# Squared activations streamed from the last column to the first in the second matmul of an MoE kernel

**Trace summary.** How to read it: one execution, slowest core, us unless ns; L and a number is a source line. 1 busy time by engine, 2 the same in 40 slices (tenths; PEclk the granted TensorE clock), 3 DMA queues, 4 the chain that set the end, 5 groups by cost and what they waited for, 6 DMA issues and landing times.

```text
span 1160.8 us, 16369 instructions
## 1 busy us (share of the span) xinstructions
PE 1156.9 (100%) x6089; PEld 961.5 (83%) x6089; DVE 750.6 (65%) x1107; ACT 516.1 (44%) x896; POOL 103.3 (9%) x146
## 2 busy tenths in 40 slices
PE   9999999999999999999999999999999999999999
PEld 7878878788887878878889988888888888888888
DVE  6887777584856758476544656875686568654562
ACT  5785555454545545454443422352245224522242
POOL 0002112121211212021000000000000000000000
PEclk9999999999999999999999999999999999999999
DMA  9799964544543453442213168466846674655354
GB/s 335 242 352 297 312 224 154 171 145 160 167 161 119 132 202 127 145 158 96 82 46 145 72 238 304 158 220 240 305 151 235 241 305 152 231 197 209 154 218 163
DMA packets 66397, 225.22 MB, mean 194 GB/s; under 512 B 6816, under 2 KB 10400, under 8 KB 58144
## 3 DMA queue, kind: packets, MB, share of 16 engines
q1 hardware_dynamic: 51184, 171.46, 41.5%
q0 software_dynamic: 15152, 52.96, 13.4%
HBM read 162.53 MB, written 61.87 MB: 193 GB/s over the span
## 4 chain that ended last, share of the span: by engine, by line
PE 100%; DVE 0%; issue 0%
PE ps_y L867 56%; PE ps_h L867 29%; PE ps_t L867 10%; PE ps_y L944 1%; PE ps_t L914 1%; PE ps_t L890 1%; PE ps_t L904 1%; PE ps_y L959 1%; PE ps_t L944 0%; PE ps_h L944 0%; PE ps_y L924 0%; PE ps_y L1000 0%; DVE stT L1864 0%; DVE v_hi L1526 0%
## 5 line engine op out<-in xcount | busy, mean ns | idle before, releaser
L867 PE MATMUL ps_y<-v_hi,X_hi 128*128 128x512 f32 (+1 forms) x572 | 218.0, 381 | 0.0
L867 PE MATMUL ps_y<-v_lo,X_hi 128*128 128x512 f32 (+1 forms) x572 | 215.7, 377 | 0.0
L867 PE MATMUL ps_y<-v_hi,X_lo 128*128 128x512 f32 (+1 forms) x572 | 215.7, 377 | 0.0
L1529 DVE TENSOR_TENSOR t<-t 128x512 f32<-128x512 f32 (+1 forms) x144 | 95.2, 661 | 133.6 <-ACT t L1323 133.6
L1323 ACT ACTIVATE t<-ps_h 128x512 f32<-128x512 f32 (+1 forms) x144 | 82.6, 573 | 172.8 <-PE ps_h L867 172.1
L867 PE MATMUL ps_y<-X_hi,s_odd 128*128 128x512 f32 x448 | 140.6, 389 | 0.0
L1227 ACT CAST v_hi<-t 128x512 fp32r<-128x512 f32 (+1 forms) x144 | 86.2, 599 | 107.9 <-DVE t L1529 103.3
L1529 DVE TENSOR_TENSOR v_lo<-t,v_hi 128x512 fp32r<-128x512 f32 (+1 forms) x144 | 95.5, 663 | 54.0 <-ACT v_hi L1227 42.4
L867 PEld LDWEIGHTS ps_y<-v_hi,X_hi 128*128 128x128 f32 x572 | 107.4, 188 | 26.0 <-issue 6.3
L867 PEld LDWEIGHTS ps_y<-v_hi,X_lo 128*128 128x128 f32 x572 | 107.4, 188 | 20.1
L867 PEld LDWEIGHTS ps_y<-v_lo,X_hi 128*128 128x128 f32 x572 | 107.4, 188 | 19.0
(11 more groups left out here) (274 smaller groups left out, 2092.5 us busy)
## 6 DMA issues: line engine op xcount, KB each, us to landing
top<-s_scratch SPq DMA_DIRECT2D x16, 1792.0 KB, 7.2
s_odd<-s_scratch SPq DMA_DIRECT2D x16, 1792.0 KB, 7.3
GA<-w_scratch SPq DMA_DIRECT2D x19, 1024.0 KB, 5.0
raw<-g_scratch SPq DMA_DIRECT2D x64, 256.0 KB
GB<-w_scratch SPq DMA_DIRECT2D x9, 1024.0 KB, 7.1
x_f<-in_x_T SPq DMA_DIRECT2D x32, 256.0 KB, 4.6
raw<-in_moe_w_in SPq DMA_DIRECT2D x32, 256.0 KB
x_t<-in_x_tok SPq DMA_DIRECT2D x8, 1024.0 KB, 5.7
```

What stands on the lines that cost most here:

```text
L867: mm = nc.tensor.matmul(dst, w, m, start=first and n == 0, stop=last and n == 2, skip_group_check=onto)
L1529: return nc.vector.tensor_tensor(dst, a, b, op)
```

**Starting point.**

| what | value |
|---|---|
| median of 3 runs | 1162.33 us (1161.7 to 1163.19) |
| the profiled execution's own time | 1162.6 us |
| span of its profile | 1160.8 us |
| busy: PE, weight loads | 1156.9 us (100%), 961.5 us (83%) |
| busy: DVE, ACT, POOL | 750.6 us (65%), 516.1 us (44%), 103.3 us (9%) |
| matmuls | 6089 |
| DMA | 225.22 MB, mean 194 GB/s |

**Task.**

```python
# attention: x (8, 8, 512, 64), state (8, 8, 32, 64), both directions, softmax in each
...
return np.concatenate([xread, sread], axis=2)         # 544 rows a batch
# then, on 4352 tokens of width 512:
h = np.maximum(x @ w_in, 0.0)                         # 512 -> 2048
x = h * h @ w_out                                     # 2048 -> 512, here called y
a = x @ w1; b = x @ w2                                # 512 -> 1024
out = (a * b @ w3) @ w_out2                           # 1024 -> 1024 -> 512
```

**Change tried.** The matmuls that make ps_y for a tile of 512 tokens read the columns of v_hi and v_lo from the last to the first: a step of -1 along the row. The 256-token tile reads them as before. Column c of each batch's ps_y thus holds token 511 - c, and so do all that follows it and the output; the host turns the token order of the eight batches round after the launch.

```diff
+        def y_cols(n):
+
+            return slice(None, None, -1) if n == C else v_cols(n)
...
                         w, moving = ((X_hi, v_hi), (X_lo, v_hi), (X_hi, v_lo))[m]
-                        last = nc.tensor.matmul(ps_y[:, o, :], w[:, 0, cols], moving[:, 0, :], start=m == 0,
+                        last = nc.tensor.matmul(ps_y[:, o, :], w[:, 0, cols], moving[:, 0, ::-1], start=m == 0,
                                                 stop=False)
...
                     last = product(ps_y[:, o, 0:n], X_hi[:, f, cols], X_lo[:, f, cols],
-                                   v_hi[:, f % 4, v_cols(n)], v_lo[:, f % 4, v_cols(n)], f == 0, f == KF - 1)
+                                   v_hi[:, f % 4, y_cols(n)], v_lo[:, f % 4, y_cols(n)], f == 0, f == KF - 1)
...
-    main = out[:n_main].reshape(nb, s // lanes, lanes, d_out).transpose(0, 2, 1, 3).reshape(nb, s, d_out)
+    main = out[:n_main].reshape(nb, s, d_out)[:, ::-1].reshape(nb, s // lanes, lanes, d_out).transpose(0, 2, 1, 3).reshape(nb, s, d_out)
```

**Predicted.** The prediction took TensorE to bound the kernel: from 1162.3 us, 1536 y matmuls saving 2 ns each take off 3.1 us, and a little more gives 1158.5 us, 8 times in 10 between 1145 and 1172.

**Outcome.** The kernel now needs 0.98% more time.

The changed kernel takes 1174.02 us (1173.71 to 1174.43), the kernel before 1162.33 us: a ratio of 1.0098 with a 95% interval of 1.0083 to 1.0112, so it is slower by 11.7 us. The profiled execution's span went from 1160.8 to 1172.1 us.

What follows compares the result with a forecast made beforehand.

Steps and rivals of the forecast that it cites:

- TensorE sets the end and pays per matmul: Whole kernel: TensorE, busy 1156.9 of 1160.8 us, sets the end; any change of time is a change of one matmul's cost.
- a part of the 13.4 ns that a matmul takes above its 512 columns is a clash with the reads of the next weights: 512-column y matmuls: 226.7 ns against 213.3 for the columns; part of the extra is moving reads clashing with next weights' reads.
- turning the reads saves the same 2 ns as the shift on the 256-token tile seemed to save: 1536 turned y matmuls: each saves about 2 ns, the difference between leftovers of 13.4 and 11.6 ns, 3.1 us in all.
- The 0.7 us that the forecast took off beyond 3.1 us: Whole kernel: the forecast allowed "a little more" than the 3.1 us saving to reach 1158.5 us.
- the h matmuls between the turned ones, which the sum put at nothing: Unchanged h matmuls: the forecast counted only the 1536 turned y matmuls and gave these no term.
- The way named for slower: Turned y matmuls: reads meet weight reads more often, a second 13.4 ns each, 1182.9 us; chance of slower by any way 0.24.
- Reading descending addresses at half the column rate: Turned y matmuls: TensorE reads descending addresses in smaller pieces; half the column rate gives about 1490 us; no separate chance.
- That the other engines keep up: VectorE and ScalarE, busy 65% and 44% of the span, should keep up with a slightly quicker TensorE.

**Why the prediction was wrong.**

The kernel became 11.7 us slower (1162.33 to 1174.02 us) where 1158.5 us, faster by 3.8 us, had been forecast.

**What cost the time.** In the rows shown, the y matmuls over 512 columns rose from 226.7 to 233.3 ns from start to start; over all 1536 it was 9.9 us in the summed timeline, 6.4 ns each, and the unchanged h matmuls between them lost another 2.0 us. The cause is the order in which the 16-byte pieces of the moving row are read; it is not the negative step as such. The same price comes with the place of the row against the weights. With the columns turned only inside groups of 4 the kernel took 1162.86 us, a ratio of 0.9996; with the groups of 4 turned and their inside forwards 1174.10 us, 1.0094. With everything forwards and the squared values merely moved by 128 bytes against the weights it took 1176.67 us, 1.0118, at the same 233.3 ns for a y matmul. In rows of matmuls alone, the weights moved alone by 32 columns gave 232.1 ns and both operands moved together 227.9 ns. With 16-bit operands a matmul took 215.8 ns forwards and backwards alike.

**That TensorE sets the end and pays per matmul: right.** It stayed busy for 1167.9 of 1172.1 us, with the same instructions and the same granted clock of 1.00. Turning the h products instead, 768 matmuls, cost 6.3 us, about half.

**That a part of the 13.4 ns that a matmul takes above its 512 columns is a clash with the reads of the next weights, which depends on place: right on the place, open on the clash.** A moving operand of one column, read 512 times, took 216.7 ns, and 64 columns read 8 times 227.9 ns, so 10 ns of the 13.4 come with going from one 16-byte piece to others. The price changed with the relative place, also when the weights alone were moved. That the moving reads meet those of the next weights was seen in no record; it is inferred from this, and 32 weight columns instead of 128 speak against its simple form, for the matmul then took 231.2 ns and no less.

**The step that failed: that turning the reads saves the same 2 ns as the shift on the 256-token tile seemed to save.** I took the 11.6 ns left over there, against 13.4 on the 512-token tiles, as a sign that the plain aligned place was a bad one. At 256 columns a shift of 80 columns (320 bytes) does help a little (119.6 to 117.9 ns in rows alone). At 512 columns the same shift hurts: 226.7 ns aligned, 229.6 at 16 or 80 columns off, 232.5 at 32. Of the plain forward places tried, the kernel already stood on the cheapest, and backwards took 233.3 ns or more at every place. The term was +6.6 ns a matmul, not -2 ns. The 0.7 us that the forecast took off beyond 3.1 us had no source either, and the h matmuls between the turned ones, which the sum put at nothing, lost 2.0 us.

**The way named for slower: near in kind, too large in size.** It had the turned reads meet the weight reads more often, for a second 13.4 ns and 1182.9 us; it was 6.6 ns, half of that. Reading descending addresses at half the column rate did not occur, and descending within each 16 bytes cost nothing (1162.86 us).

**That the other engines keep up: right.** VectorE and ScalarE were busy for 750.6 and 515.8 us, 0.3 us off before at most, and the chain that ended last is 99% TensorE's own.

**What stays open.** Why forwards at the aligned place costs 10 ns and backwards 17 is not explained: fewer weight columns did not lower it (231.2 ns with 32), the widths gave no simple law, moving weights and row together by one column raised it to 237.9 ns, turning the columns inside every 64 bytes took 266.7 ns, and one order took 222.1 ns in one sequence and 227.9 ns in another.

**What to carry to other kernels.**

Where TensorE is full with matmuls on 32-bit operands, its price per matmul depends on where the moving row lies against the weights within 256 bytes and on the order of its 16-byte pieces: measure it start to start in the timeline, for each width by itself, since a shift that helps 256 columns can hurt 512. A difference of leftovers between two widths says nothing of the sign at one of them. An order that wins in a row of equal matmuls must be tried in the kernel: reading the y columns in 4-column pieces 64 bytes apart saved 4.6 ns a matmul in a row alone and only 1.4 us in the kernel; with all products over 512 tokens in that order and the tile of squared values moved by 64 bytes it was 8.7 us (ratio 0.9922).

**What the runs showed of the hardware.**

- Reading the moving operand backwards within each 16 bytes is free (ratio 0.9996), and so is taking 256-byte groups from the last to the first (0.9995); turning the order of all 16-byte pieces costs 6.6 ns for 512 columns. Turning the columns inside every 64 bytes costs 40 ns (266.7 ns).
- Forward reads in pieces of 16 bytes that lie 256 bytes apart take 277.9 ns, 51 ns more than the plain row; 64 bytes apart they can take 220.0 ns, less than the plain row.
- All this is for 32-bit operands. With 16-bit ones, aligned, a matmul of 512 columns takes 215.8 ns forwards and backwards, each with its own weight load.
- On 256 columns, 48 columns off the weights, a matmul takes 113.8 ns against 119.6 aligned.
- The cost of a matmul depends on its neighbours: unchanged h matmuls rose from 226.7 to 230 ns between turned y matmuls.
